# Token and dim order changed by 32x32 blocks on VectorE and 16 transfers a tile

## The diff under test

In block 1 VectorE transposes each third of `x_t` in blocks of 32x32 into a buffer `blocks` (one instruction for 128x384), and 16 transfers a unit carry its blocks to their places in `x` (lines of 3x32 dims, 384 bytes). In block 2 VectorE transposes each chunk of `x` the same way, and 16 transfers a unit carry the blocks to `x_t`, from which ScalarE and VectorE split. The products by the identity of both and ScalarE's copies to `x` are gone. `x` now holds its dims in another order ("lines"), so the columns of `w_ch2` and rows of `m_ch1` are permuted on the host, and the last residual sum is three instructions a chunk, which put the dims back. The transposes stand in the steps where `act` stands (unit 0: steps 1 to 3), the statistics of a unit in step 2 of its own steps (unit 0: step 8). The diff, cut to its core:

```diff
+SQ = 32
+BLOCKS = P // SQ
+LINE = KD * SQ
+TURNED = 16 * BLOCKS * BLOCKS
-TURN_AT = [(2, 4, 6), (1, 1, 3)] + [(0, 1, 2)] * (NU - 3) + [(-4, -3, -2)]
+TURN_FIRST_AT = (1, 2, 3)
+    for k, s in enumerate(TURN_FIRST_AT):
+        then.setdefault(s, []).append(("turn", k))
     for u in range(NU):
-        for j, f in enumerate(TURN_AT[u]):
-            at = then.setdefault(u * NF + f, [])
-            at.insert(0 if u * NF >= GROUPS_AT[LATE - PAIRS] else len(at), ("turn", u * HC + j))
-        then.setdefault(u * NF + max(TURN_AT[u][-1] + 2, -1), []).append(("stats", u))
+        then.setdefault(u * NF + (2 if u else 8), []).append(("stats", u))
...
-            then[made[u * PAIRS + k + 1]].append(("act", u * KD + k))
+            then[made[u * PAIRS + k + 1]] += [("act", u * KD + k), ("turn", u * KD + k)]
...
-STATS_AT, INPUT_AT, INPUT2_AT = 5, 7, 6
+STATS_AT, INPUT_AT, INPUT2_AT = 5, 7, 7
+TURN2_AT, TURN2_FIRST_AT = (0, 1, 2), (8, 9, 10)
...
 # SyncE
             def fill_gaps(u):
                 sy.wait_ge(s_y_t, 2 * (u * PAIRS + 1))
                 if u:
-                    sy.wait_ge(s_turn, HC * u)
+                    sy.wait_ge(s_turn, KD * u)
...
+            def turn_rows(u):
+                b, c, chunks = UNITS[u]
+                sy.wait_ge(s_turn, KD * (u + 1))
+                for i in range(BLOCKS):
+                    for j in range(BLOCKS):
+                        src = blocks[i * SQ:(i + 1) * SQ, j, :, :, :].rearrange("p c k r -> p c (k r)")
+                        dst = x[j * SQ:(j + 1) * SQ, b, c:c + chunks, i * LINE:(i + 1) * LINE]
+                        engine.dma_start(dst, src).then_inc(s_x, 16)
+            def feed(r, n):
+                sy.wait_ge(s_turn2, n_turned(r, n))
...
+                for j in range(BLOCKS):
+                    for i in range(BLOCKS):
+                        engine.dma_start(lines2[i * SQ:(i + 1) * SQ, j, :, :, :],
+                                         blocks2[j * SQ:(j + 1) * SQ, i, :, :, :]).then_inc(s_x2, 16)
...
             def rest(r):
                 for g in range(2 * KD + 2, PIECES):
+                    if g == 2 * KD + 6:
+                        feed(r, NU)
                     load_weight(r, g)
                 for n in range(NU, NT):
+                    if n + 1 < NT:
+                        feed(r, n + 1)
                     store(r, n)
...
                 load_item(m)
                 if m % PAIRS == 1:
                     fill_gaps(m // PAIRS - 1)
+                if m % PAIRS == 0 and m >= 2 * PAIRS:
+                    turn_rows(m // PAIRS - 2)
+            turn_rows(NU - 2)
             fill_gaps(NU - 1)
             token_weights(0)
+            turn_rows(NU - 1)
 # ScalarE
-                    if what == "turn":
...
-                        engine.activation(dst, src[:, :, :, 0:D], ACT.Copy).then_inc(s_x)
...
-                        engine.activation(dst, src[:, :, :, D:ROW_B], ACT.Copy).then_inc(s_x)
             def block_input(r, n, k):
...
+                    src, hi = lines2[:, :, k, :, :], act_lines(act_hi, n, k)
+                    ac.wait_ge(s_x2, TURNED * n_lines(r, n))
 # VectorE
+            def turn(m):
+                u, k = divmod(m, KD)
+                ve.wait_ge(s_y_t, 2 * (u * PAIRS + k + 2))
+                ve.wait_ge(s_gap, 96 * (u + 1))
+                if u:
+                    ve.wait_ge(s_x, TURNED * u)
+                src = x_t[:, k, :].rearrange("p (c j t) -> p c j t", c=HC, t=SQ)
+                dst = blocks[:, :, :, k, :].rearrange("p j c r -> p c j r")
+                engine.transpose(dst, src).then_inc(s_turn)
+            def turn2(r, n, j):
+                b, c, _ = ALL[n]
+                ve.wait_ge(s_xm, n_tile(r, b * NC + c + j))
...
+                src = x[:, b, c + j, :].rearrange("p (i k r) -> p i k r", i=BLOCKS, k=KD)
+                engine.transpose(blocks2[:, :, :, j, :], src).then_inc(s_turn2)
             def statistics(r, n):
-                    ve.wait_ge(s_x, 2 * HC * (n + 1))
+                    ve.wait_ge(s_x, TURNED * (n + 1))
             def residual(r, n):
...
-                        engine.tensor_tensor(dst, acc[j][:, 0:DIM], x[:, b, c, :], ALU.add).then_inc(s_res)
+                        for to, at, src in zip(in_pairs(dst), in_pairs(acc[j][:, 0:DIM]), in_lines(x[:, b, c, :])):
+                            last = engine.tensor_tensor(to, at, src, ALU.add)
+                        last.then_inc(s_res)
 # TensorE
-                    if what == "turn":
...
-                        for k in range(KD):
-                            t = engine.transpose(hid_banks[BANK_AT[0][what, m]][:, k * P:(k + 1) * P], x_t[:, k, cols],
-                                                 ident[:, :])
-                        t.then_inc(s_turn)
...
-                        if n + 1 < NT and 0 <= f - INPUT2_AT < KD:
-                            block_input(r, n + 1, f - INPUT2_AT)
```

More of the change, by code:

```diff
@@ L186, in mix_plan @@
     plan[last + 1].append(("weight", 2 * KD + 1))
+    for j, f in enumerate(TURN2_FIRST_AT):
+        plan.setdefault(last + f, []).append(("turn", NU, j))
     b, g = B - 1, 2 * KD + 2
@@ L225, in bank_uses @@
             for what in () if r else PLAN.get(n * NF + f, ()):
-                if what[0] == "turn":
-                    use(what, two())
                 if what[0] == "sums" and what[1] + 1 < LATE or what[0] == "product" and what[1] + 2 >= LATE:
@@ L236, in bank_uses @@
             use(what, next(all_five))
-        if what[0] == "input":
-            use(("in", NU, what[1]), 2 + what[1])
     five = itertools.cycle(range(5))
@@ L246, in bank_uses @@
                 use(("up", t), next(five))
-            if n + 1 < NT and 0 <= f - INPUT2_AT < KD:
-                use(("in", n + 1, f - INPUT2_AT), next(five))
     return at, before
@@ L281, in build_program @@
         x_t = sb("x_t", [P, KD, HT])
+        blocks = sb("blocks", [P, BLOCKS, HC, KD, SQ])
         bn = sb("bn", [P, 2, 6])
@@ L347, in build_program @@
         s_bn, s_aggr, s_var, s_rstd, s_norm = (sem(n) for n in ("s_bn", "s_aggr", "s_var", "s_rstd", "s_norm"))
+        s_turn2, s_x2 = sem("s_turn2"), sem("s_x2")
         s_in, s_act_hi, s_act = sem("s_in"), sem("s_act_hi"), sem("s_act")
@@ L362, in n_in, with n_fed, n_lines, n_turned @@
             return (r * NT + n) * KD + k + 1
-        def n_fed(r, n, k=KD - 1):
-            return n_in(r, n - NU, k)
+        def n_fed(n, k=KD - 1):
+            return n * KD + k + 1
+        def n_lines(r, n):
+            return r * NU + n - NU + 1
+        def n_turned(r, n, j=HC - 1):
+            return (n_lines(r, n) - 1) * HC + j + 1
         def n_t(r, t):
@@ L435, in y_rows, with act_lines @@
             return [x_t[lo:hi, p - 1, :] if p else y_s[lo:hi, :] for lo, hi in HEADS]
+        blocks2 = blocks[:, :, :, :, :].rearrange("p j c k r -> p (j c k r)").rearrange(
+            "p (i k c t) -> p i k c t", i=BLOCKS, k=KD, c=HC)
+        lines2 = x_t[:, :, :].rearrange("p k t -> p (k t)").rearrange("p (j k c t) -> p j k c t", j=BLOCKS, k=KD, c=HC)
+        def act_lines(half, n, k):
+            return half[:, n % 2, k, :].rearrange("p (c j t) -> p j c t", c=HC, j=BLOCKS)
         block = base.enter_context(nc.Block())
@@ L447, in load_weight @@
                     if r:
-                        sy.wait_ge(s_gx, 2 * B * PAIRS)
+                        sy.wait_ge(s_gx, 4 * B * PAIRS)
                     else:
@@ L503, in fill_gaps @@
                         engine.dma_start(x_t[hi:hi + GAP, k, :], src).then_inc(s_gap, 16)
+            def turn_rows(u):
[8 more added lines that the diff above has]
+                sy.wait_ge(s_turn2, n_turned(r, n))
+                if n > NU:
+                    sy.wait_ge(s_act, n_in(r, n - 1))
+                elif r:
+                    sy.wait_ge(s_in, n_fed(NU - 1))
+                else:
+                    sy.wait_ge(s_act, n_in(r, NU - 1))
+                    sy.wait_ge(s_turn, KD * NU)
+                for j in range(BLOCKS):
+                    for i in range(BLOCKS):
+                        engine.dma_start(lines2[i * SQ:(i + 1) * SQ, j, :, :, :],
+                                         blocks2[j * SQ:(j + 1) * SQ, i, :, :, :]).then_inc(s_x2, 16)
             def load_recurrent():
@@ L509, in load_recurrent @@
                     if q:
-                        sy.wait_ge(s_gx, 2 * q)
+                        sy.wait_ge(s_gx, 4 * q)
                     engine.dma_start(g_f[:, :], f_t[b, p, :, :]).then_inc(s_gin, 16)
@@ L717, in stages @@
                         if p and u:
-                            ac.wait_ge(s_turn, HC * u)
+                            ac.wait_ge(s_turn, KD * (u - 1) + p)
                             ac.wait_ge(s_act, n_in(0, u - 1, p - 1))
@@ L726, in block_input @@
                 w = width(n)
-                src, hi = bank_of(n < NU)[BANK_AT[r]["in", n, k]][:, 0:w], act_hi[:, n % 2, k, 0:w]
-                ac.wait_ge(s_in, n_fed(r, n, k))
+                if n < NU:
```

(83 more changed lines are left out.)

10 lines of the change are left out of this document (removed).

## What the kernel has to compute

```python
f = 1.0 / (1.0 + np.exp(-f_logit))
for t in range(S):
    state = f[:, :, t, :, None] * state + np.einsum('bhd,bhe->bhde', k[:, :, t], v[:, :, t])
    y[:, :, t] = np.einsum('bhd,bhde->bhe', q[:, :, t], state)
x = y.transpose(0, 2, 1, 3).reshape(B, S, 384)
# block 1
mu = np.mean(x, axis=-1, keepdims=True)
var = np.mean((x - mu) ** 2, axis=-1, keepdims=True)
xn = (x - mu) / np.sqrt(var + 1e-06) * g_ln
x = x + np.maximum(xn @ w_ch1, 0.0) @ w_ch2           # 384 -> 1536 -> 384
# block 2
h = np.maximum(x.transpose(0, 2, 1) @ w_tok1, 0.0) @ w_tok2   # 768 -> 256 -> 768
u = x + h.transpose(0, 2, 1)
out = u + np.maximum(u @ m_ch1, 0.0) @ m_ch2          # 384 -> 1536 -> 384
```

## The kernel as it stood

| | before |
|---|---|
| time, median of 3 runs | 808.36 us (808.34 to 808.6) |
| profiled execution, time | 810.0 us |
| its span | 808.2 us |
| TensorE matmul (PE) busy | 786.1 us (97%) |
| TensorE weight load (PEld) busy | 750.0 us (93%) |
| VectorE (DVE) busy | 416.9 us (52%) |
| ScalarE (ACT) busy | 227.8 us (28%) |
| GpSimd (POOL) busy | 52.1 us (6%) |
| mean granted TensorE clock | 0.995 |

### One profiled run, no edit

The page is one execution under the profiler, slowest core; times in us unless marked ns, Lnnn a source line. Parts: engine busy times, 40 slices in busy tenths (PEclk is TensorE's granted clock), DMA queues, the critical chain, the costliest instruction groups (busy, mean ns, idle before and its releaser), DMA issues.

```text
span 808.2 us, 13067 instructions
## 1 busy us (share of the span) xinstructions
PE 786.1 (97%) x5430; PEld 750.0 (93%) x5430; DVE 416.9 (52%) x816; ACT 227.8 (28%) x475; POOL 52.1 (6%) x58
## 2 busy tenths in 40 slices
PE   7988999999999999999999999999999999999997
PEld 5687898999999999999999999999999999999997
DVE  7896689766677666774354365422222222222221
ACT  3643333232233232232431232312121212121210
POOL 2330111010000000000000000000000000000000
PEclk9999999999999999999999999999999999999999
DMA  9912212212121221200202220000000000000000
GB/s 244 261 41 63 78 40 69 65 44 67 41 67 50 58 67 40 69 1 8 79 1 79 79 79 1 1 30 1 30 1 30 1 29 1 30 1 30 1 30 33
DMA packets 37332, 39.21 MB, mean 49 GB/s; under 512 B 16017, under 2 KB 34705, under 8 KB 37265
## 3 DMA queue, kind: packets, MB, share of 16 engines
q1 hardware_dynamic: 36720, 37.50, 16.3%
q10 hardware_dynamic: 544, 0.79, 0.3%
HBM read 32.38 MB, written 4.72 MB: 46 GB/s over the span
## 4 chain that ended last, share of the span: by engine, by line
PE 85%; DVE 8%; issue 4%; ACT 1%; DMA 1%; SPq 0%; POOL 0%; DVEq 0%; ACTq 0%; POOLq 0%
PE bank L1253 12%; PE bank L1274 12%; PE bank L1255 12%; PE bank L1254 12%; PE bank L1276 12%; PE bank L1275 12%; PE bank L1198 2%; PE bank L1169 2%; PE bank L1160 2%; PE bank L1184 1%; DVE scores L912 1%; DVE fs L844 1%; PE bank L1337 1%; PE bank L1335 1%; PE bank L1336 1%
## 5 line engine op out<-in xcount | busy, mean ns | idle before, releaser
L961 DVE SCALAR_TENSOR_TENSOR hid_lo<-bank,hid_hi 128x384 fp32r<-128x384 f32 x192 | 106.7, 556 | 285.0 <-ACT hid_hi L741 284.4
L741 ACT ACTIVATE hid_hi<-bank 128x384 fp32r<-128x384 f32 x192 | 94.5, 492 | 446.2 <-PE bank L1255 446.2
L1253 PE MATMUL bank<-act_hi,w_hi 128*128 128x384 f32 x576 | 195.2, 339 | 4.5 <-DVE hid_lo L961 3.5
L1274 PE MATMUL bank<-w_hi,hid_hi 128*128 128x384 f32 x576 | 197.0, 342 | 0.0
L1255 PE MATMUL bank<-act_hi,w_lo 128*128 128x384 f32 x576 | 193.1, 335 | 0.0
L1276 PE MATMUL bank<-w_hi,hid_lo 128*128 128x384 f32 x576 | 192.9, 335 | 0.0
L1275 PE MATMUL bank<-w_lo,hid_hi 128*128 128x384 f32 x576 | 192.8, 335 | 0.0
L1254 PE MATMUL bank<-act_lo,w_hi 128*128 128x384 f32 x576 | 192.6, 334 | 0.0
L1253 PEld LDWEIGHTS bank<-act_hi,w_hi 128*128 128x128 f32 x576 | 108.2, 188 | 6.6 <-DVE hid_lo L961 4.1
L1274 PEld LDWEIGHTS bank<-w_hi,hid_hi 128*128 128x128 f32 x576 | 108.2, 188 | 0.7 <-issue 0.7
L1254 PEld LDWEIGHTS bank<-act_lo,w_hi 128*128 128x128 f32 x576 | 108.4, 188 | 0.0
(11 more groups left out here) (73 smaller groups left out, 682.2 us busy)
## 6 DMA issues: line engine op xcount, KB each, us to landing
fs<-in_f_t SPq DMA_DIRECT2D x32, 168.0 KB, 2.5
ks<-in_k_t SPq DMA_DIRECT2D x32, 168.0 KB, 2.7
qs<-in_q_t SPq DMA_DIRECT2D x32, 168.0 KB, 3.4
vs<-in_v_n SPq DMA_DIRECT2D x32, 144.0 KB, 3.2
w_raw<-in_m_ch SPq DMA_DIRECT2D x6, 768.0 KB, 4.6
out<-o_sb SPq DMA_DIRECT2D x24, 192.0 KB, 2.0
w_raw<-in_w_ch SPq DMA_DIRECT2D x5, 768.0 KB, 10.8
t_raw<-in_w_tok SPq DMA_DIRECT2D x2, 768.0 KB, 5.4
```

Of the source, the lines that this page charges most:

```text
L741: engine.activation(hid_hi[:, t % HID, 0:w], src, ACT.Relu).then_inc(s_hid_hi)
L961: engine.scalar_tensor_tensor(hid_lo[:, t % HID, 0:w], src, 0.0, hid_hi[:, t % HID, 0:w].bitcast(F32), ALU.max, ALU.subtract).then_inc(s_hid)
L1253: engine.matmul(pb, w1_hi[:, k, cols], hi, start=k == 0, stop=False)
L1274: engine.matmul(dst, hid_hi[:, i, cols], w2_hi[:, f, :], start=f == 0, stop=False)
```

## Measured

New time over old: 0.9832, so faster.

| | before | after |
|---|---|---|
| time, median | 808.48 us (808.34 to 810.93, 4 runs) | 796.4 us (794.41 to 797.19, 4 runs) |
| profiled execution, time | 810.0 us | 794.41 us |
| its span | 808.2 us | 792.6 us |
| TensorE matmuls | 5430, 786.1 us busy | 5286, 769.7 us busy |
| VectorE busy | 416.9 us | 438.5 us |

The ratio after to before is 0.9832, 95% interval 0.981 to 0.9855: faster by 12.1 us by the medians and by 13.6 us by the ratio.

The account below looks back on a forecast made before the run. TensorE was taken to bound the kernel, so removed work saves time nearly one for one: 808.4 - 15.8 + 1 + 2 + 0.3 = 795.9 us; predicted 796.0 us, range 793.0 to 801.5.

Parts of the forecast that it names:

- nine products by the identity a unit: TensorE, both blocks: removing nine products saves 0.99 us a set, 15.8 us for sixteen sets.
- a crowded opening: Unit 0, 40 to 60 us: VectorE nearly full, transposes delay and transfers stand ahead of unit 1's; 1 + 2 us added.
- the last sum in three parts: At the end: splitting the last sum into three parts adds about 0.3 us.
- all other new work hidden: Both blocks: VectorE's transposes fit into its free time, and the transfers mostly fit between transpose and use.
- VectorE's transposes: Both blocks: 48 transposes at 0.55 to 1.1 us each, 26 to 53 us in all, fit VectorE's free time.
- The transfers: Sixteen a unit at 0.59 us an issue hold the queue 9.4 us; about five steps of 4 us until use.
- The way to a slower kernel that was feared: Block 1: late transfers stall VectorE and TensorE 2 us or more in each of 8 units; about 812 us; slower 0.05.
- The step that failed: Opening: unit 0's transfers stand ahead of unit 1's gap transfers and loads; a wait of 1 to 3 us.

Follow-up runs that it names:

- Block 2's input alone: Kernel before, with only block 2's input turned by VectorE and transfers instead of products by the identity; 799.5 us beside 809.71, ratio 0.9868.
- block 1's output alone: Changed kernel, with block 2's input made by products by the identity again; 804.18 us beside 809.71, ratio 0.9936.
- the longer split: Changed kernel, with ScalarE's w_hi of the piece split in unit 0's step 1 made by three instructions instead of one; 793.9 us, ratio 0.9789.

## Review

### Why the prediction was right, and the step that was not

The prediction was 796.0 us and the time 796.4. It summed: nine products by the identity a unit taken from TensorE, which is never idle in steady work (15.8 us for 16 sets); 3 us given back in a crowded opening; 0.3 us for the last sum in three parts; all other new work hidden.

**The main cause: 144 products by the identity left a full TensorE.** TensorE is busy 99.3 of 100 us in block 1 and 140.0 of 140 in block 2, so their time is saved one for one. When 144 products that no one reads or waits for were put back into the changed kernel, it took 812.29 us instead of 796.4: 15.9 us, against the 15.8 predicted, and 14.4 to 16.1 us by the other ways to take the difference. Block 2's input alone made block 2 8.4 us shorter (326.2 to 317.8 us in the trace), block 1's output alone made units 1 to 7 7.3 us shorter (379.3 to 372.0), about 1.05 us for each set of nine. With the products put back, units 1 to 7 stayed 0.9 us under the kernel before (378.4 us), in which TensorE waits 1.6 us at 421 us for xs_lo, a wait that the changed kernels do not have; so 0.9 of block 1's 7.4 us is not the products' own time. The records give each of these products 272 ns of duration; 0.11 us is what one costs, as the spacing of the products behind them shows. Going by durations, 39 us would have been forecast.

**VectorE's transposes are cheap and nearly all hidden.** Predicted 0.55 to 1.1 us, measured 0.57 us for 128x384 fp32. TensorE's work from the first residual sum of block 1 on shows nothing of them. The Trainium skill, in "VectorE: DVE Perf Modes", section "The three transpose paths", says that VectorE turns only 32x32 blocks, each by itself; the trace agrees in so far as 16 transfers a unit must put them in place.

**The transfers are hidden too.** Predicted 0.59 us an issue, measured 0.60 and 0.59; landing takes 1.9 us. No compute engine's list of waits has a transfer of blocks in it, in block 1 or block 2. The way to a slower kernel that was feared (a stall of 2 us in each unit) did not occur.

**The last sum** was predicted to cost 0.3 us, as the durations (347 + 2 x 245 ns instead of 550) suggest. But VectorE's instructions overlap in the records too. The last three parts of the changed kernel take 0.69 us from start to end, where the one instruction before took 0.56, so 0.13 us more:

```profile
788.25 0.69 DVE L1063 TENSOR_TENSOR o_sb<-bank,x 128x192 f32<-128x192 f32 x3 [0.36 <-PE bank L1361]
```

**The step that failed is why the opening costs 3 us.** The prediction took 1 us for VectorE's load in unit 0, which would eat what unit 0's set of products saves, and 2 us for a wait, as unit 0's transfers stand ahead of the gap transfers and loads of unit 1. The first came out: from the first product up to the first residual sum unit 0 took 62.1 us before the change and 61.7 and 62.2 in two traces after it, so the 1.0 us of its nine products was lost. The second did not: those 16 transfers went out from 59.3 to 69.6 us, ahead of loads and gap transfers, but in both traces of the changed kernel no compute engine waited for a transfer of any kind between 40 and 380 us. (With the transposes moved later ScalarE did wait 3.7 us for the gap transfers behind them; TensorE waited no more than 0.3 us there.) What stood in its place is a meeting of GpSimd and VectorE. Half a microsecond of transpose in step 1 turned the order in which the two went: GpSimd's product for qs (the queries times their decays), begun 0.05 us after ScalarE had finished w_hi, the high part of a weight from which VectorE next makes its low part w_lo, took 4.18 us instead of 1.01, the second w_lo behind it 3.35 instead of 1.74, and TensorE waited 3.5 us for ks (the keys over their decays) instead of 1.0. With that w_hi made 0.2 us longer and the transposes left where they were, the product took 1.02 us, the second w_lo 1.74, the wait was 1.9 us and the time 793.9 us. With unit 0's three transposes moved one or two steps later instead, the wait was 1.46 us and the kernel took 792.43 us beside 796.47. So the meeting is 1.6 of the 2.0 us by which the wait came down with the transposes moved; the remainder fits the transposes' own place ahead of ks.

**TensorE's clock is the other part, and the total was hit partly by luck.** In the changed kernel the products behind the 3.5 us wait start every 0.32 us for some 2 us, where 0.17 is usual: 1.2 GHz instead of 2.4, and the granted clock of 55 to 60 us is 0.67. With the transposes later that stretch has 1.00; with the longer split and a wait of 1.89 us it is 0.68, which is why the first residual sum came 0.6 to 1.1 us sooner there and 2.6 to 3.1 us sooner with the transposes later. The kernel before has such a stretch too, behind a 2.2 us wait for hid_lo (0.77 in 75 to 80 us), so what moving the transposes gives back is partly a loss that was in the kernel all along: unit 0 takes 59.1 us then, 3.0 less than before the change, of which the nine products are 1.0.

The traces and the medians also differ. Block 1 from its first residual sum on and block 2 became 15.4 us shorter in the traces and unit 0 no longer, but the medians differ by only 12.1 us. Most of the rest goes with the clock of the whole execution. In 39 executions of the kernel before, those with a mean granted clock of 0.997 took 807.1 to 808.4 us, and those with 0.988 or 0.989 took 813.5 to 813.8: about 0.6 us for each 0.001. (Waits and a lower clock come together, so this shows how they go, not which causes which.) Their median clock was 0.995. The four executions of the changed kernel had 0.990 to 0.992, which at that rate is an estimated 2 to 3 us, and those with the transposes later 0.995 to 0.997. So the 3 us that the prediction gave back in the opening met a cost of about that size, but by this estimate 2 to 3 us of it are the clock's and none is the transfers'.

**A gain that the prediction did not count** is a bank. The products by the identity took one of the two banks that the products up use in turn, so the products up behind unit 0's third set had to wait for the very bank that the products up before them had filled: 2.15 us until hid_lo was made from it. Without these sets the other bank comes next, nine products up go in between, and the longest wait for hid_lo there is 1.0 us. It is 2.12 us in the kernel where only block 2's input was changed, and 1.02 us with the 144 products put back into the banks of the products up: it follows the bank and not the products' time. This relief of about 1 us in unit 0 offset part of the longer wait for ks. The two waits, before and after:

```profile
72.73 0.44 PE L1253 MATMUL bank<-act_hi,w_hi 128*128 128x384 f32 x1 [2.15 <-DVE hid_lo L961]
```

```profile
76.06 0.40 PE L1237 MATMUL bank<-vs,k_tok 128*64 128x48 f32 x8 [1.01 <-DVE hid_lo L1037]
```

What stays open: why the executions of the changed kernel have the lower mean clock, which no run isolates (its traces have it in the first 30 us too, where nothing was changed), and how the 4.0 us between 796.47 and 792.43 split exactly, as the opening alone moves an execution by up to 3.6 us.

### What to carry to other kernels

On an engine that is never idle, price what is removed by the spacing of starts in the timeline, not by the duration of the record (0.11 us against 0.27 here), and prove it by putting the work back with nobody waiting for it. Price what is added in the one stretch where several engines are full at once, and look there for instructions of GpSimd or VectorE that take longer than their like: a product at four times its usual time is a wait that no list of waits shows. A move of half a microsecond in the static order cost or gave some 3 us there, so a change in that stretch deserves two or three placements before it is judged.

### What the runs showed of the hardware

- Where GpSimd's product of two SBUF tensors met VectorE's subtraction of two SBUF tensors, one of the two records was longer than elsewhere: 4.18 us for 1.01, or 2.25 and 3.35 us for 1.74. In seven profiled executions, and in the eighth made to test it, the outcome followed one order: w_hi done 0.15 to 0.22 us after qs began, and qs took 1.01 or 1.02 us with the w_lo behind it stretched to about 2.25; w_hi done 0.05 to 0.15 us before qs began, and qs took 4.18 us and ended 0.85 to 0.87 us behind w_lo. The Trainium skill, in "SBUF — State Buffer", section "SBUF: two separate sides", says that VectorE instructions with two SBUF inputs and GpSimd instructions that read SBUF use one pair of ports in turn, held for a whole instruction, and that whichever starts first gets them. With the first part the traces agree. With the second this case does not: qs began at 47.29 and w_lo at 48.91 us in the changed kernel, and qs still came second.
- So qs waited through the 1.75 us of a reciprocal with one input as well, which in the other traces ran beside it unhindered. It fits that VectorE claims the ports for the w_lo queued behind the reciprocal as soon as it is ready. Only the order of readiness was tested, not this reading.
- TensorE's granted clock fell to its lower level (1.2 GHz) behind or in waits of 1.89, 2.1, 2.2 and 3.5 us between 50 and 80 us, for 3 to 4 us in five traces and 6 to 7 us in two, of which an estimated half is lost where TensorE has work, as products start every 0.32 us instead of 0.17. It did not fall behind one of 1.46 us at 54 us, but it did behind one of 1.47 us at 21 us in the kernel with block 2's input alone, so the length of a wait does not decide it by itself.
- One transpose of 32x32 blocks over 128x384 fp32 takes VectorE 0.57 us, also with a strided output, little more than its other instructions of this shape (0.55 us).
- A transfer of 36 KB between SBUF places holds the issuing queue for 0.59 to 0.60 us and lands 1.9 us after issue.
